# Transposes of pair i-2 moved behind the value matmuls of pair i-3 in TensorE's attention rounds

## The edit

Within one round, `values(i - 3)` is now issued before `turn_p(i - 2)`. Everything else is as before.

```diff
-                    if 0 <= i - 2 < NP:
-                        turn_p(i - 2)
                     if 0 <= i - 3 < NP:
                         values(i - 3)
+                    if 0 <= i - 2 < NP:
+                        turn_p(i - 2)
```

More of the change, by code:

```diff
@@ L649, in _ @@
                             means(b + 1, 2 * (i - NP) + 1, VS[1])
+                    if 0 <= i - 3 < NP:
+                        values(i - 3)
                     if 0 <= i - 2 < NP:
                         turn_p(i - 2)
-                    if 0 <= i - 3 < NP:
-                        values(i - 3)
             pe.wait_ge(o_sb, B * T - 1 + START)
```

## The program it belongs to

```python
k_sum = k.reshape(B, H, nb, block, D).max(axis=3)          # B=2, H=8, S=768, D=64, block=32
v_sum = v.reshape(B, H, nb, block, D).mean(axis=3)
scores_l = scale * np.matmul(q, k.transpose(0, 1, 3, 2))
mask_l = np.abs(pos[:, None] - pos[None, :]) < window      # window = 16
scores_s = scale * np.einsum('bhsd,bhnd->bhsn', q, k_sum) + np.log(block)
scores_all = np.concatenate([np.where(mask_l, scores_l, -1e9), scores_s], axis=-1)
a = np.exp(scores_all - np.max(scores_all, axis=-1, keepdims=True))
a = a / (np.sum(a, axis=-1, keepdims=True) + 1e-09)
out = np.matmul(a, np.concatenate([v, v_sum], axis=2))
# ...
h = x @ w_in; g = np.where(h > 0, h, np.exp(np.minimum(h, 0)) - 1); x = g @ w_out
# ... then the experts: relu(x[mask] @ w1[e]) @ w2[e], scaled per token
```

## Where the time went without the edit

| what | value |
|---|---|
| median of 3 runs | 664.23 us (662.56 to 669.09) |
| the profiled execution's own time | 666.58 us |
| its span in the profile | 664.9 us |
| granted TensorE clock, mean | 0.964 |
| TensorE busy | 608.2 us, 91% of the span |
| VectorE busy | 307.8 us, 46% |
| ScalarE busy | 286.0 us, 43% |

### One profiled run, no edit

How to read it: one execution, slowest core, us unless ns; L and a number is a source line. 1 busy time by engine, 2 the same in 40 slices (tenths; PEclk the granted TensorE clock), 3 DMA queues, 4 the chain that set the end, 5 groups by cost and what they waited for, 6 DMA issues and landing times.

```text
span 664.9 us, 11248 instructions
## 1 busy us (share of the span) xinstructions
PE 608.2 (91%) x3093; PEld 487.5 (73%) x3094; DVE 307.8 (46%) x749; ACT 286.0 (43%) x605; POOL 77.5 (12%) x120
## 2 busy tenths in 40 slices
PE   5899989999999999999999999815899999999993
PEld 3577657777888878888778888713788887788872
DVE  6388768983333342332431332572822226962210
ACT  3477567764444443333443333602622126852211
POOL 8100000010000000001000020021011112112001
PEclk9899989999999999999999999955899999999997
DMA  9868171312111100030000033026932015921100
GB/s 228 152 126 219 48 133 44 80 47 65 49 47 49 32 1 0 0 62 1 0 0 0 0 63 126 0 64 230 398 104 64 32 32 187 339 79 37 32 16 21
DMA packets 58294, 53.29 MB, mean 80 GB/s; under 512 B 43179, under 2 KB 45259, under 8 KB 58268
## 3 DMA queue, kind: packets, MB, share of 16 engines
q1 hardware_dynamic: 52572, 37.42, 20.7%
q0 software_dynamic: 5696, 15.57, 8.2%
HBM read 46.62 MB, written 7.14 MB: 81 GB/s over the span
## 4 chain that ended last, share of the span: by engine, by line
PE 80%; DVE 8%; ACT 4%; issue 3%; DMA 2%; SPq 1%; DVEq 0%; ACTq 0%; POOL 0%; POOLq 0%
PE bank L547 74%; PE bank L611 2%; PE bank L755 2%; DMA estage<-in_moe_w 1%; PE bank L736 1%; DVE nmax L1058 1%; ACT wexp L825 1%; DMA kst<-in_k 1%; DVE probn L1072 1%; PE bank L665 1%; DVE g_lo L1020 1%; DVE gfull L1203 1%; SPq L292 1%; PE bank L582 1%; PE bank L561 1%
## 5 line engine op out<-in xcount | busy, mean ns | idle before, releaser
L1203 DVE SCALAR_TENSOR_TENSOR gfull<-hexp,bank 128x512 f32<-128x512 f32 x48 | 33.0, 688 | 149.2 <-ACT hexp L927 149.2
L925 ACT ACTIVATE hexp<-bank 128x512 f32<-128x512 f32 x48 | 28.7, 598 | 131.0 <-PE bank L547 131.0
L547 PE MATMUL bank<-wexp,xs_hi 128*128 (+1 forms) x240 | 78.7, 410 | 3.1 <-DVE xs_lo L1020 1.4
L547 PE MATMUL bank<-wout_hi,g_hi 128*128 128x512 f32 x192 | 76.3, 397 | 4.9 <-DVE g_lo L1020 4.9
L547 PE MATMUL bank<-wout_lo,g_hi 128*128 128x512 f32 x192 | 74.8, 390 | 0.0
L547 PE MATMUL bank<-x_hi,win_hi 128*128 128x512 f32 x192 | 74.8, 390 | 0.0
L547 PE MATMUL bank<-wout_hi,g_lo 128*128 128x512 f32 x192 | 74.8, 390 | 0.0
L547 PE MATMUL bank<-x_hi,win_lo 128*128 128x512 f32 x192 | 74.7, 389 | 0.0
L547 PE MATMUL bank<-x_lo,win_hi 128*128 128x512 f32 x192 | 74.7, 389 | 0.0
L547 PE MATMUL bank<-wexp,hs_hi 128*128 x240 | 59.5, 400 | 1.8 <-ACT hs_hi L825 1.8
L547 PEld LDWEIGHTS bank<-wexp,xs_hi 128*128 128x128 f32 x240 | 46.6, 195 | 15.8 <-issue 2.8
(11 more groups left out here) (187 smaller groups left out, 1010.4 us busy)
## 6 DMA issues: line engine op xcount, KB each, us to landing
estage<-in_moe_w SPq DMA_DIRECT2D x40, 512.0 KB, 6.1
stage<-in_moe_w_in POOLq DMA_DIRECT2D x16, 256.0 KB, 3.7
stage<-in_moe_w_out POOLq DMA_DIRECT2D x16, 256.0 KB, 2.9
x_rows<-xrow SPq DMA_DIRECT2D x3, 1026.0 KB
kst<-in_k SPq DMA_DIRECT2D x12, 256.0 KB, 5.2
qst<-in_q SPq DMA_DIRECT2D x12, 256.0 KB, 4.7
vst<-in_v SPq DMA_DIRECT2D x4, 768.0 KB, 6.8
vmain<-in_v SPq DMA_DIRECT2D x10, 256.0 KB, 4.4
```

The lines of the kernel that those rows point to most:

```text
L547: return pe.matmul(o, l, r, start=start, stop=stop, skip_group_check=True)
L925: act.activation(hexp[:, f % 2, :], HB[f % 2][:, :], ACT.Relu, scale=-1.0).then_inc(h_neg, 1)
L1203: dve.scalar_tensor_tensor(out=gfull[:, f % 2, :], in0=hexp[:, f % 2, :], scalar=-1.0, in1=HB[f % 2][:, :], op0=ALU.add, op1=ALU.max).then ...
```

## Forecast, written ahead of the run

The prediction took TensorE to bound attention, with VectorE close behind. Terms of +4.5, +0.5 and +1 us gave near +6 us, less what slack in VectorE's lateness hides: 669.5 us, range 664 to 676.

## On the chip

Change in run time: +1.4%.

The changed kernel took 674.03 us (median of 4 runs, 672.13 to 676.52) against 664.5 us for the kernel before: ratio 1.0136, 95% interval 1.0073 to 1.0198. Two more sets of runs of the same kernel gave 671.25 us (ratio 1.0103, 1.0055 to 1.0151) and 672.44 us (ratio 1.0120, 1.0087 to 1.0153). All 12 runs together have a median of 672.44 us; 80 later runs of the kernel before have 665.4 us. The change costs about 7 us, 1.1%.

A forecast was written before the change was run, and what follows sets the result against it.

The forecast's parts named there:

- Late copies in every third round: Attention rounds: value matmuls wait about 0.45 us for ScalarE's probT copy in every third of 48 rounds, +7 us.
- The probn wait given back: Attention rounds: the transposes' wait for probn, up to 0.28 us, 1.3 us per batch, comes back, 2.5 us less.
- the rounds with scores: Attention rounds: +7 us of late copies less 2.5 us given back, +4.5 us.
- the wait for vtail at the start: Start of attention: values(0) already waits 2.3 us for vtail and the transposes no longer fill it, +0.5 us.
- The end of the second batch: Last rounds of the second batch: two probT copies of 0.49 us each stand bare, +1 us.
- slack in VectorE's lateness: Whole sum: slack that hides part of the total near +6 us; no separate size given.
- The way to the other side: Attention rounds: probn waits hold the rounds back and copies are mostly early, 661 us; chance of over 1% faster 0.06.

## Looking back

### Why the forecast was right in its cause and total, and wrong in its parts

**The main cause.** Putting the value matmuls ahead of the transposes takes away the 0.5 us of transposes that had covered ScalarE's copy of the transposed probabilities (probT). In ScalarE's queue the copy stands behind two exponentials and in every third round behind a 0.62 us weight split. TensorE, which had been busy for all of the window from 50 to 65 us, now waits for the copy: its weight loads for the value matmuls wait 3.8 us for it instead of 0.9 in the window from 29 to 82 us. At full clock attention became 6.3 us longer, and the kernel went from 664.5 to 674.0 us in the first comparison, 665.4 to 672.4 us over all runs. With the split moved behind the copy, rounds 8 to 22 of the first batch fell back from 34.59 to 33.10 us (33.31 before the change). The same edit in the old order changed them only from 33.31 to 33.02 us.

**Late copies in every third round, +7 us.** The forecast took 0.45 us for every third of 48 rounds from one round whose copy ended 0.45 us after the values would want it. That round did lose 0.52 us (2.12 to 2.64 us). The others lost less, 0.13 to 0.39 us. The least, 0.13 us, is a round with the q transposes, which give the copy more time. Six late rounds in rounds 4 to 22 of the first batch add up to 2.03 us, 0.34 us each. One of them is not the split's: there VectorE's maxima came late, and its 2.53 us became 2.65 us when only the split was moved. In both batches together 14 late rounds cost about 4 us, 0.29 us each, where the forecast had 16 at 0.45 us.

**The probn wait given back, -2.5 us.** The transposes' wait for the normalised rows (probn) did go in the first batch, from 1.3 us to nothing. It shortened rounds by only 0.43 us there and by 0.8 us in the second batch, 1.2 us and not 2.5: rounds 6 and 18 of the first batch, which had this wait too, got a longer one for the copy in its place (2.27 to 2.59 us). Net, the rounds with scores cost 2.8 us in both batches, not 4.5, and the wait for vtail at the start another 0.32 us, not 0.5. In the kernel before, moving VectorE's norm ahead took the wait out of single rounds and brought nothing in the sum (33.24 against 33.31 us over 15 rounds), since others then waited for the copy. Only with ScalarE's order mended too did the rounds fall to 32.61 us.

**The end of the second batch, +1 us.** It measured 1.53 us (6.47 to 8.00). The forecast counted two copies with nothing to cover them, at 0.49 us each. Such a copy leaves TensorE 0.58 us without a matmul, twice, and the first of the three rounds also waits, 1.3 us, for a copy behind the last exponentials and a split. Before the change TensorE waited there 0.53 us for the normalised rows and 0.31 us for a copy.

**The end of the first batch, missing from the sum.** It measured 1.65 us, the largest single item. The forecast's sum has no term for it. In these rounds TensorE also transposes the keys of the next batch. The transposes of the probabilities, now behind the 0.7 us of value matmuls, make the probT copy later; it holds up the key copies behind it on ScalarE, and the next key transposes need them (0.64 us, twice). With those copies ahead of it the stretch went back to 13.10 us, from 14.81 with the change and 13.16 before.

**The total.** 6.3 us at full clock against a forecast of near 6: the missing item (1.65 us) and the excess in the rounds with scores (1.7 us) are nearly equal. The agreement of the sum is partly luck. The median of 674.0 us in the first comparison is above the forecast 669.5 us and near the upper edge of 676. The slowdown of 1.4% there, and of 1.1% over all runs, is in the forecast's class of over 1% slower, to which it gave a chance of 0.35, and not in the one it held most likely (within 1%, 0.59). About 0.7 us of the distance is the cut from the sum to 669.5 for slack in VectorE's lateness; no such slack showed apart from the smaller round term. The rest is the spread between executions: over all runs the changed kernel took 672.4 us.

**The clock.** Executions of one kernel differ by up to 8.7 us of span because the granted clock falls in some of them, at the starts of the batches, at the end of the second, and behind the MLP. The clock was 0.77 in one trace of the changed kernel from 145 to 160 us and 1.00 in two others. It touches both kernels: 80 later runs of the kernel before lie between 660.8 and 668.8 us. At an equal mean clock of 0.968 the kernels are 7.0 us apart by a straight line through each set of runs; 0.7 us of that is in no stretch that was compared, and stays open. I did not show that the added waits make falls more frequent: filling them with extra matmuls left the time at 672.45 against 671.25 us. The variant with only the last rounds reordered had a mean clock of 0.963 in 10 runs and 0.968 before, and lost 6.4 us where its stretches account for 3.1; whether that is the change or chance stays open. The Trainium skill (TensorE: Matmul & The Clock Gate, Part 1) says that TensorE's cold phase at the start differs from run to run of the same kernel. These traces agree: round 1 of the first batch took 3.74, 4.08 and 5.19 us in three traces of the changed kernel.

**The way to the other side.** The forecast's alternative, that the waits for probn hold the rounds back and the change would give 661 us, did not come: their end gave back 1.2 us, against about 4 us lost to late copies.

### What to carry to other kernels

In a software pipeline the order on one engine is a promise to the others: before moving a consumer forward, look up when its producer's copy ends and what stands before it in that engine's queue, in steady rounds and again in the rounds where the pipeline drains. A late copy can also hold up what stands behind it, so follow the queue one step further than the operand that moved. And when two waits lie one behind the other, taking away one can bring nothing. Compare stretches between the same instructions at the same clock, for medians of a few runs do not resolve 2 us in 665.

### What the hardware showed

Two traces of one kernel agree to 0.1 us in every stretch of the table that had clock 1.00 in both (33.30 and 33.31 us over 15 rounds), and yet their spans differ by 3.9 us before and 8.7 us after; 8.5 us of the latter lie in stretches where one of them has a lower granted clock. The clock column does not show every slow stretch near the start: round 1 of the first batch took 3.74 us in one trace of the changed kernel and 5.19 us in another, both with 1.00 in that column, and its four matmuls for the block means took 1.88 and 3.06 us. Nine extra bf16 matmuls of 384 columns fitted into the waits of an 8.00 us stretch without lengthening it.
